# Attention in fp32: the last 64 of 576 keys handled as 64 partitions instead of as a zero-padded block of 128

### What does this kernel compute?

```python
# q, k, v: (4 batches, 8 heads, 576, 64) fp32
scores = q @ k^T / sqrt(64)
kth    = 32nd largest score of each row
attn   = softmax(where(scores >= kth, scores, -1e9))     # rows of 576 keys
x      = (attn @ v)  -> 2304 tokens x 512
h      = max(x @ w1, x @ w2, x @ w3);  x = h @ w_out       # 512 -> 768 -> 512
# then a mixture of 8 experts: gate by softmax, the best expert alone,
# out = gate_w * (relu(x @ w1[e]) @ w2[e])                  # 512 -> 1024 -> 512
```

### What does the change do?

The last block is turned with its 64 real columns of probabilities as weights, into 64 partitions of PSUM; ScalarE copies those 64 partitions; the value product of this block uses 64 rows of values and of turned probabilities. The zeros beside them, in `probs` and in `v_sb`, are no longer set, and the semaphore for the latter is gone.

```diff
+def keys_in(c):
+
+    return P if c < FULL else KREST
+
...
-            probs = hb("probs", [P, PROB_BUFS, GROUP, KB * P])
+            probs = hb("probs", [P, PROB_BUFS, GROUP, SEQ])
...
-            nc.gpsimd.memset(probs[:, :, :, SEQ:KB * P], 0.0).then_inc(pads_ready, 1)
             nc.gpsimd.memset(logits[:, :, :], 0.0).then_inc(pads_ready, 1)
-
-            pool.wait_ge(pads_ready, 2)
-            nc.gpsimd.memset(v_sb[KREST:P, :, FULL, :], 0.0).then_inc(v_pads_ready, 1)
-            pool.wait_ge(v_pads_ready, 1)
-
...
                 act.wait_ge(transposed, r * KB + c + 1)
-                nc.scalar.copy(probsT[:, :, c, :], d_ps[:, c % 2, 0:2 * BLK].rearrange("p (h q) -> p h q", h=2))\
+                n = keys_in(c)
+                nc.scalar.copy(probsT[0:n, :, c, :], d_ps[0:n, c % 2, 0:2 * BLK].rearrange("p (h q) -> p h q", h=2))\
                   .then_inc(probsT_copied, 1)
...
-            act.wait_ge(pads_ready, 2)
+            act.wait_ge(pads_ready, 1)
...
                 for i, at in ((0, 0), (2, P), (1, 2 * P)):
-                    ins = nc.tensor.transpose(d_ps[:, c % 2, at:at + P],
-                                              probs[:, r % PROB_BUFS, i, c * P:(c + 1) * P], ident[:, :])
+                    ins = nc.tensor.transpose(d_ps[0:keys_in(c), c % 2, at:at + P],
+                                              probs[:, r % PROB_BUFS, i, c * P:c * P + keys_in(c)], ident[:, :])
                 ins.then_inc(transposed, 1)
...
-                if r == 0:
-                    pe.wait_ge(v_pads_ready, 1)
...
                         ins = nc.tensor.matmul(o_ps[h * HEAD:(h + 1) * HEAD, 0:BLK],
-                                               v_sb[:, slot, c, h * HEAD:(h + 1) * HEAD], probsT[:, h, c, :],
+                                               v_sb[0:keys_in(c), slot, c, h * HEAD:(h + 1) * HEAD],
+                                               probsT[0:keys_in(c), h, c, :],
                                                start=(c == 0), stop=(c == KB - 1))
```

More of the change, by code:

```diff
@@ L567, in program @@
         sum_pads_ready = sem("sum_pads_ready")
-        v_pads_ready = sem("v_pads_ready")
         scores_ready = sem("scores_ready")
```

### Where does the old version spend its time?

One profiled execution on the slowest core, in us unless ns is written; L12 is line 12 of the kernel. 1 busy time (PEld: TensorE's weight loads), 2 busy tenths in 40 slices (PEclk: granted clock), 3 DMA queues, 4 the chain that ended last, 5 costly groups with the idle time before them and its releaser, 6 DMA issues.

```text
span 939.3 us, 17673 instructions
## 1 busy us (share of the span) xinstructions
PE 893.5 (95%) x5132; PEld 690.4 (74%) x5133; DVE 719.3 (77%) x2191; ACT 566.0 (60%) x1274; POOL 618.3 (66%) x592
## 2 busy tenths in 40 slices
PE   5698989999999999999999999999999999999997
PEld 2354958668685777759686786858686898998996
DVE  6999999999999999999999999999803721251211
ACT  3776778678777787778786787766532321332221
POOL 7989888877877798868888778774552421231221
PEclk9799999999999999999999999999999999999999
DMA  8612112321212212121211221111052161116110
GB/s 268 209 46 60 48 47 68 97 83 46 70 47 58 67 49 69 44 72 57 58 57 46 82 59 56 48 37 37 16 157 93 46 225 42 48 36 233 45 56 33
DMA packets 69270, 70.84 MB, mean 75 GB/s; under 512 B 15456, under 2 KB 50560, under 8 KB 69184
## 3 DMA queue, kind: packets, MB, share of 16 engines
q1 hardware_dynamic: 65264, 59.44, 20.9%
q0 software_dynamic: 3920, 10.40, 3.5%
HBM read 59.05 MB, written 10.76 MB: 74 GB/s over the span
## 4 chain that ended last, share of the span: by engine, by line
PE 82%; issue 6%; DVE 5%; ACT 4%; POOL 3%; DMA 0%; SPq 0%; DVEq 0%; POOLq 0%; ACTq 0%
PE m_ps L1443 19%; PE m_ps L1525 11%; PE m_ps L1469 9%; PE o_ps L1416 8%; PE s_ps L1508 8%; PE t_ps L1400 6%; PE m_ps L1457 6%; PE s_ps L1383 4%; PE o_ps L1508 3%; PE s_ps L1378 3%; DVE top L1171 2%; PE t_ps L1378 2%; PE m_ps L1476 2%; PE m_ps L1462 1%; PE t_ps L1497 1%
## 5 line engine op out<-in xcount | busy, mean ns | idle before, releaser
L823 POOL TENSOR_TENSOR scores<-scores,below 128x576 f32<-128x576 f32 x144 | 182.6, 1283 | 90.0 <-ACT below L961 89.6
L1443 PE MATMUL m_ps<-xT,w_sb 128*128 128x192 f32 x1152 | 200.6, 328 | 1.6 <-ACT xT L1003 1.6
L1443 PEld LDWEIGHTS m_ps<-xT,w_sb 128*128 128x128 f32 x1152 | 185.5, 190 | 5.6 <-issue 3.6
L1171 DVE MAX8 top<-upper 128x8 f32<-128x288 f32 x384 | 159.3, 448 | 0.3 <-issue 0.3
L996 ACT COPY probsT<-t_ps 128x384 f32<-128x384 f32 x240 | 106.6, 492 | 38.3 <-PE t_ps L1400 38.3
L1173 DVE MATCH_REPLACE8 upper<-top,upper 128x288 f32<-128x288 f32 x288 | 125.4, 443 | 0.2 <-issue 0.2
L831 POOL TENSOR_SCALAR probs<-probs,inverse 128x576 f32<-128x576 f32 x144 | 105.1, 748 | 30.9 <-DVE inverse L1161 30.7
L1400 PEld LDWEIGHTS t_ps<-ident,probs 128*128 128x128 f32 x720 | 86.1, 141 | 44.8 <-issue 20.7
L1400 PE MATMUL t_ps<-ident,probs 128*128 128x128 f32 x720 | 103.6, 275 | 13.0 <-ACT probsT L996 11.8
L969 ACT ACTIVATE probs<-scores,shift 128x576 f32<-128x576 f32 x144 | 111.9, 784 | 2.3 <-POOL scores L823 1.8
L961 ACT ACTIVATE below<-scores,steep_kth 128x576 bf16<-128x576 f32 x144 | 109.4, 777 | 2.2
(11 more groups left out here) (208 smaller groups left out, 1749.9 us busy)
## 6 DMA issues: line engine op xcount, KB each, us to landing
k_sb<-keys_t SPq DMA_DIRECT2D x48, 288.0 KB, 2.6
v_sb<-values SPq DMA_DIRECT2D x48, 256.0 KB, 2.7
raw<-e_w SPq DMA_DIRECT2D x12, 1024.0 KB, 5.3
maxout_rows<-x_rows SPq DMA_DIRECT2D x18, 256.0 KB, 2.2
q_sb<-queries_t SPq DMA_DIRECT2D x48, 64.0 KB, 2.5
w_sb<-w SPq DMA_DIRECT2D x2, 1536.0 KB, 8.5
q_rest<-queries_t SPq DMA_DIRECT2D x96, 16.0 KB, 2.3
v_sb<-values SPq DMA_DIRECT2D x48, 32.0 KB, 2.6
```

The source lines that it names most:

```text
L823: nc.gpsimd.tensor_tensor(scores[:, r % RING, i, :], scores[:, r % RING, i, :], below[:, i, :], ALU.subtract).then_inc(masked_ready, 1)
L1171: nc.vector.max(best, src).then_inc(topk_step, 1)
L1443: ins = nc.tensor.matmul(dst[:, a * BLK:(a + 1) * BLK], w_sb[:, w, c, (first + a) * P:(first + a + 1) * P], xT[:, m % 2, c, b % SPAN * BLK ...
```

### How fast was the old version?

| | |
|---|---|
| median of 3 runs | 941.09 us (941.05 to 941.23) |
| the profiled execution, its own time | 940.93 us |
| its span in the profile | 939.3 us |
| mean granted TensorE clock | 0.989 |
| PE busy (matmul) | 893.5 us, 95% |
| DVE busy | 719.3 us, 77% |
| POOL busy | 618.3 us, 66% |
| ACT busy | 566.0 us, 60% |
| chain that ended last | PE 82%, issue 6%, DVE 5%, ACT 4%, POOL 3% |

### What happened to the run time?

The edit cost 0.59% of the run time.

| | before | after |
|---|---|---|
| median | 941.07 us (6 runs) | 946.61 us (6 runs, 946.57 to 946.66) |
| span of the profiled execution | 939.3 us | 945.0 us |
| granted TensorE clock, mean | 0.989 | 0.988 |
| PE busy | 893.5 us | 901.1 us |

The ratio after to before is 1.0059, 95% interval 1.0046 to 1.0072: slower by 5.5 us. The forecast was 951 us.

A forecast was written before the change was run, and what follows sets the result against it. The prediction took TensorE as the bound, VectorE close behind; 2.6 added shape changes x 0.10 us x 48 rounds gave 12.5 us, taken as 10, hence 951 us, range 942 to 957.

The forecast's parts named there:

- TensorE is the bound and what is added to its stream comes through: In the 48 attention rounds, TensorE is busy about 98.6 of every 100 us; additions move the end nearly in full.
- narrower work removes nothing from the stream: Last block: three transposes still take 0.32 us, value products still stream 192 columns; the change removes little.
- a change of shape costs 0.10 us: On TensorE, products of another array shape start later: 0.42 against 0.32 us behind three transposes, thus 0.10 us more.
- the narrow transposes are a change of shape: Last block's 64-column transposes among full-shape products: one entry per round, an exit in about five rounds of eight.
- 1.6 of the 2.6 changes a round: Added shape changes per attention round at 0.10 us each: 1.6 at the narrow transposes, one at the last value pair.
- the value pair is one change: The last pair of value products goes to 64 rows: one shape entry more per round, at 0.10 us.
- of which 10 was taken: Sum of added shape changes, 12.5 us, taken as 10: some may fall into existing waits, or the last value pair be free.

### Why the forecast had the right direction and nearly twice the size

**The main cause, shown.** The kernel became 5.5 us slower (941.07 to 946.61) because the value product's last pair uses 64 rows of the array where the four pairs before it use 128. Going over costs 0.148 us (1.924 against 1.776 us for a value product, medians of 48 rounds), of which 0.10 stands ahead of the first pass in the new shape and 0.05 behind it (an fp32 product is made in two passes, each a matmul record of the profile). With this part of the change alone, on top of the kernel before, it took 947.10 us; with the rest of the change and the value products on 128 rows again, 940.76 against 941.03. With the 64-row pair moved to the middle of the five, where it has a border on both sides, the value product rose to 2.075 us and the kernel to 953.25.

**That TensorE is the bound and what is added to its stream comes through: right for 40 of 48 rounds.** Taken at the start of each round's value products, the lag of the changed kernel behind the kernel before was 0.09 us in the ninth round and 5.52 us in the last, growing by 0.14 a round; the last value product added its own 0.15 us. In the first rounds TensorE has room, busy 43.7 of 50 us while VectorE has 49.5 and GpSimd 48.5 (the kernel before; the columns are the stretch, its length, the busy us of PE, PEld, DVE, ACT and POOL with their instructions, the granted clock, the DMA share and GB/s):

```profile
50.00:100.00 50.00, 43.66 (x224) 26.94 (x223) 49.46 (x158) 37.94 (x87) 48.48 (x41) 0.97 0.20 55
100.00:200.00 100.00, 96.27 (x573) 69.71 (x571) 98.27 (x315) 72.63 (x170) 82.18 (x77) 1.00 0.23 67
```

The forecast read TensorE as busy for 98.6 of every 100 us from 100 us on, which holds from 200 us (the row from 100 us has 96.3), and multiplied by all 48 rounds. That step was mis-sized: 40 rounds pay, from the one whose value product starts at 158 us. That the chain over VectorE, ScalarE and GpSimd hides the rest is read from these rows and was not tested.

**That narrower work removes nothing from the stream: right, but for 0.03 us in a few rounds.** Three transposes with 64 columns of weights keep 109 ns from start to start, and the value products their 192 columns: 162 ns for one pass of the two heads' products together. The pair on 64 rows shows no time beyond that of its borders. Only where the transposes of the last block follow an idle TensorE, in 11 of 48 rounds, does the second start 0.135 us behind the first and not 0.165; one such place, after and then before (the idle time and what ended it stand at the end):

```profile
251.96 0.52 PE L1399 MATMUL t_ps<-ident,probs 128*64 128x128 f32 x3 [1.15 <-ACT probsT L995]
```

```profile
250.85 0.55 PE L1400 MATMUL t_ps<-ident,probs 128*128 128x128 f32 x3 [1.15 <-ACT probsT L996]
```

**That a change of shape costs 0.10 us: right as to the gap, too small as a whole.** The forecast took it from the gap ahead of the new shape (0.42 against 0.32 us behind three transposes). The first pass in the new shape is also followed by its second 0.05 us later than usual (213 against 162 ns). The price is 0.148 us. The weight loads (PEld) of the changed kernel show what goes missing at a border:

```profile
312.56 0.47 PEld L1413 LDWEIGHTS o_ps<-probsT,v_sb 128*64 128x64 f32 x6
313.31 0.19 PEld L1413 LDWEIGHTS o_ps<-probsT,v_sb 64*64 64x64 f32 x4 [0.28 <-issue]
313.78 0.42 PEld L1471 LDWEIGHTS m_ps<-ident,x_rows 128*128 128x128 f32 x4 [0.28 <-issue]
```

Within a shape, the load for a pass starts while the pass before it streams, 0.16 us ahead of its own. Into the pair on 64 rows and out of it, the loads pause for 0.28 us, and the next one starts 1 to 3 ns ahead of its own pass (48 entries; 46 exits, those without a wait of TensorE). Why a load is not made ahead across a border is not shown.

**That the narrow transposes are a change of shape: wrong, and the largest miss.** This was 1.6 of the 2.6 changes a round. They stand among 128x128 products with the same distances as wide ones, 0.33 us for three and 0.42 us when the scores on 64 rows follow, in the kernel after as before. Their weights, too, are loaded ahead: here the load starts at 321.60 us and the first of the three transposes at 321.76.

```profile
321.60 0.38 PEld L1399 LDWEIGHTS t_ps<-ident,probs 128*64 128x64 f32 x3
```

The number of weight columns that the profile prints (128*64) is therefore not the array's shape: the value products print the same 128*64, run two heads side by side 6 ns apart, and pay at both ends; the transposes print it, run one behind the other, and pay at neither. The Trainium skill, "TensorEngine Tiling (Array Packing)", section "Restrictions", lists the transpose mode with FP32 input among what column tiling disables. By that, these transposes would go on the whole array; the missing gaps agree, but no run here reads the array's mode itself.

**That the value pair is one change: right.** The Trainium skill, "TensorEngine Tiling (Array Packing)", section "Key Properties", says that changing the tiling mode, and not just the tile, drains TensorE. The trace agrees: the two heads alternate between tiles at no cost, and 128x64 to 64x64 costs 0.148 us. The pair put first in the sum, behind scores that are on 64 rows too, gave 946.62 us: its first pass starts 0.333 us behind the last of the scores, as in the kernel before, and the added border is on its other side. It is the change of shape that counts, not that of rows.

**The sum with measured terms.** 1 change x 0.148 us x 40 rounds = 5.9 us, with 0.1 us from the rounds ahead of them and less 0.35 us that the rest of the change saves (below), is 5.7 us, the distance between the two profiled executions (5.67; the medians are 5.5 apart). The forecast had 2.6 x 0.10 x 48 = 12.5, of which 10 was taken. Two errors upward (changes, rounds) outweighed one downward (price). That the time still fell inside the forecast's 942 to 957 us is in part luck: the largest term of the sum (the narrow transposes, 7.7 of 12.5 us) measured nothing, and with the right price and the same counts the sum would have been 2.6 x 0.148 x 48 = 18.5 us.

**What stays open.** With the narrow transposes and copies the last round's value product started 0.31 us earlier than without them beside the kernel before, and 0.39 us earlier beside the kernel with the 64-row pair alone. From the ninth round on the first of these savings is 0.35 us. Half of it (0.17 us) is explained by the transposes behind an idle TensorE, six of them in this stretch; 0.11 us lies between the two tiles of scores on 64 rows, in nine rounds, and was not traced to a cause. The total time of the kernel with the narrow transposes alone can't be told from that of before (ratio 0.9997, 0.9988 to 1.0007).

### What carries over to other kernels?

On this TensorE stream without gaps, cutting rows or weight columns of a product saved nothing, since the moving columns kept its time (162 ns for 192 columns, at 128 rows as at 64); where the cut makes the array change its shape, each border costs 0.15 us, here 40 times. So count the borders between shapes in the order of the stream, keep work of one shape together, and leave zeros in a block that would otherwise be alone in its shape (941.07 us with them, 946.61 without). Whether an operation is a shape of its own is seen from the distance to its neighbours in the trace, and from whether its weights are loaded ahead, and not from the sizes printed beside it.

### What did the runs show of the hardware that was not expected?

- Two value products of 128x64, one for each half of the columns, start 6 to 7 ns apart and both stream 192 columns in 162 ns; the same holds for 64x64. So ten products of two passes each (five blocks, two heads) take ten passes' time, 1.78 us with the first pass's 0.05 and the way out's 0.10.
- A change of shape has two parts: 0.10 us ahead of the first pass and 0.05 us between it and the second. It is the same for 64x128 to 128x64, 64x128 to 64x64, 128x64 to 64x64 and back, as far as it can be read (0.332 us of entry in two cases, 259 to 263 ns in three). The load of the new shape's first weights starts with its pass, and not 0.16 us ahead of it.
- A transpose with 64 weight columns among products of the full shape pays none of it. Behind an idle TensorE the second such transpose comes 0.03 us sooner than with 128 columns (0.135 against 0.165 us).
